# Row products of a transform in two column strips, and a new order of its spectral products, unfolding, signs, sum and inverse rows

## What was changed

The row products of a unit's two parts are split into two matmuls each: the even part (64 stationary columns) onto output partitions 0 to 63 and the odd part (55 columns) onto partitions 64 to 118. The odd part's moving operand is the table shifted by 54 columns, with the cosines repeated at its end, so that its two halves come out swapped, and ScalarE copies all 119 partitions at once. TensorE runs a unit's inverse rows ahead of the column products and computes and signals the odd half first. VectorE unfolds a unit first, and puts the two spectral products between unfolding, signs and sum. The network's second weights are kept once per strip (128 columns rather than 256), with two memsets less.

```diff
@@ -80,7 +80,7 @@
     time, real = slots()
     f = np.arange(H1)
     a = 2.0 * np.pi * ((np.arange(N1)[:, None] * f[None, :]) % N1) / N1
-    dft_rows = np.concatenate([np.cos(a), -np.sin(a)], 1)
+    dft_rows = np.concatenate([np.cos(a), -np.sin(a), np.cos(a)], 1)
     p = 2.0 * np.pi * ((np.arange(H2)[:, None] * np.arange(N2)[None, :]) % N2) / N2
     gap = np.zeros((ODD - H2, N2))
     dft_cols = np.concatenate([np.concatenate([np.cos(p), gap, np.sin(p)], 0),
@@ -211,14 +211,14 @@
     def sem(name):
         return ctx.enter_context(nc.semaphore(name))
 
-    dft_rows = sb("dft_rows_sb", [NP, 2 * H1])
+    dft_rows = sb("dft_rows_sb", [NP, 3 * H1])
     dft_cols = sb("dft_cols_sb", [128, 2 * N2])
     idft_cols = sb("idft_cols_sb", [NP, NSLOT])
     idft_rows = sb("idft_rows_sb", [NP, 2 * N1])
     sign = sb("sign_sb", [NP, NSLOT])
     window = sb("window_sb", [NP, NPOS])
     w1 = sb("w1_sb", [2 * KF, 2 * KF])
-    w2 = sb("w2_sb", [2 * KF, 2 * D])
+    w2 = sb("w2_sb", [2 * KF, D])
     zero = sb("zero_sb", [NB * 128 - ROWS, D])
     X = [sb(f"X{k}", [NP, G, NSLOT]) for k in range(NX)]
     V = [sb(f"V{k}", [NP, G, NSLOT]) for k in range(NX)]
@@ -305,14 +306,14 @@
         sp.dma_start(w1[0:KF, 0:KF], io["w1"]).then_inc(mlp_in, 16)
         sp.dma_start(posT[:, 0:M0 * MC], io["posT"][:, 0:M0 * MC]).then_inc(pos_in[0], 16)
         sp.dma_start(w1[KF:2 * KF, KF:2 * KF], io["w1"]).then_inc(mlp_in, 16)
-        sp.dma_start(w2[0:KF, 0:D], io["w2"]).then_inc(mlp_in, 16)
-        sp.dma_start(w2[KF:2 * KF, D:2 * D], io["w2"]).then_inc(mlp_in, 16)
+        sp.dma_start(w2[0:KF, :], io["w2"]).then_inc(mlp_in, 16)
+        sp.dma_start(w2[KF:2 * KF, :], io["w2"]).then_inc(mlp_in, 16)
         sp.dma_start(window[:], io["window"]).then_inc(mlp_in, 16)
         sp.dma_start(posT[:, M0 * MC:], io["posT"][:, M0 * MC:]).then_inc(pos_in[1], 16)
         for dst, name in ((sign, "sign"), (dft_rows, "dft_rows"), (dft_cols, "dft_cols"),
                           (idft_cols, "idft_cols"), (idft_rows, "idft_rows")):
             sp.dma_start(dst[:], io[name]).then_inc(tables_in, 16)
-        sp.wait_ge(cleared, 7)
+        sp.wait_ge(cleared, 5)
         sp.dma_start(att[1 + ROWS:1 + NB * 128, 0:D], zero[:]).then_inc(tail_out, 16)
 
         def store(c, part):
@@ -368,7 +369,7 @@
             if m == 0:
                 pe.wait_ge(pos_in[0], 16)
                 pe.wait_ge(mlp_in, 16 * 5)
-                pe.wait_ge(cleared, 6)
+                pe.wait_ge(cleared, 4)
             if m == M0:
                 pe.wait_ge(pos_in[1], 16)
             if m >= 2:
@@ -384,7 +385,7 @@
                 for h in range(2):
                     f = slice(h * KF, (h + 1) * KF)
                     mm = nc.tensor.matmul(ps[m % 2][0:N1, h, a * D:(a + 1) * D], hid[m % 2][f, a * N1:(a + 1) * N1],
-                                          w2[f, h * D:(h + 1) * D], start=True, stop=True)
+                                          w2[f, :], start=True, stop=True)
             mm.then_inc(filt_mm, 1)
 
         hidden(0)
@@ -393,8 +394,8 @@
             filt(m)
             if m + 2 < NM:
                 hidden(m + 2)
-        for n in range(WARM_FOLD):
-            nc.tensor.matmul(ps[3][0:N1, 1, 0:2 * D], hid[0][:, 0:N1], w2[:], start=True, stop=True)
+        for n in range(2 * WARM_FOLD):
+            nc.tensor.matmul(ps[3][0:N1, 1, 0:D], hid[0][:, 0:N1], w2[:], start=True, stop=True)
 
         def rows(g):
 
@@ -410,8 +411,11 @@
             p = rows_ps(g)
             for a in range(2):
                 for c in range(G):
-                    mm = nc.tensor.matmul(p[0:KW, a, c * 2 * H1:(c + 1) * 2 * H1], W[g % 2][0:N1, a, c, 0:KW],
-                                          dft_rows[0:N1, :], start=True, stop=True)
+                    f = slice(c * 2 * H1, (c + 1) * 2 * H1)
+                    nc.tensor.matmul(p[0:ODD, a, f], W[g % 2][0:N1, a, c, 0:ODD], dft_rows[0:N1, 0:2 * H1],
+                                     start=True, stop=True)
+                    mm = nc.tensor.matmul(p[ODD:KW, a, f], W[g % 2][0:N1, a, c, ODD:KW], dft_rows[0:N1, H1:3 * H1],
+                                          start=True, stop=True)
             mm.then_inc(rows_mm, 1)
 
         def cols(g):
@@ -447,21 +451,20 @@
                 pe.wait_ge(q_ready, t)
             else:
                 pe.wait_ge(spec_ready, NU)
-            for x in range(2):
+            for x, done in ((1, irows_odd), (0, irows_mm)):
                 z = Z[t % 2][0:2 * H1, :, x * H2:(x + 1) * H2, :].rearrange("p a i c -> p a (i c)")
-                mm = nc.tensor.matmul(ps[3][0:N1, x, 0:W4], idft_rows[0:2 * H1, x * N1:(x + 1) * N1], z,
-                                      start=True, stop=True)
-            mm.then_inc(irows_mm, 1)
+                nc.tensor.matmul(ps[3][0:N1, x, 0:W4], idft_rows[0:2 * H1, x * N1:(x + 1) * N1], z,
+                                 start=True, stop=True).then_inc(done, 1)
 
         pe.wait_ge(tables_in, 16 * 5)
         rows(0)
         rows(1)
         for g in range(NG + 2):
             t = g - NU
+            if 0 <= t - 2 < NT:
+                irows(t - 2)
             if g < NG:
                 cols(g)
-            if 0 <= t - 2 < NT:
-                irows(t - 2)
             if 0 <= t - 1 < NT:
                 icols(t - 1)
             if g + 2 < NG:
@@ -480,12 +483,8 @@
             act.wait_ge(rows_mm, g + 1)
             if g >= 2:
                 act.wait_ge(cols_mm, g - 1)
-            p = rows_ps(g)[:, :, 0:F4]
-            q = p.rearrange("p a (c x f) -> p a c x f", c=G, x=2)
-            nc.scalar.activation(A[g % 2][0:ODD].rearrange("p a c x f -> p a (c x f)"), p[0:ODD], ACT.Copy)
-            for x in range(2):
-                cp = nc.scalar.activation(A[g % 2][ODD:KW, :, :, x, :], q[ODD:KW, :, :, 1 - x, :], ACT.Copy)
-            cp.then_inc(a_ready, 1)
+            nc.scalar.activation(A[g % 2][0:KW].rearrange("p a c x f -> p a (c x f)"),
+                                 rows_ps(g)[0:KW, :, 0:F4], ACT.Copy).then_inc(a_ready, 1)
 
         def keep_spectrum(g):
 
@@ -494,7 +493,7 @@
 
         def after_irows(t):
 
-            act.wait_ge(irows_mm, t + 1)
+            act.wait_ge(irows_odd, t + 1)
             if t >= 2:
                 act.wait_ge(r_ready, t - 1)
             nc.scalar.activation(OD[t % 2], ps[3][0:N1, 1, 0:W4], ACT.Copy).then_inc(odd_ready, 1)
@@ -555,7 +554,7 @@
                     [N1, GP // 2, 2, D]),
                 op=ALU.mult).then_inc(filt_win, 1)
             if m == EARLY:
-                dve.wait_ge(cleared, 6)
+                dve.wait_ge(cleared, 2)
                 dve.wait_ge(filt_win, EARLY + 1)
                 fold_plain(0, KNOWN - H2)
             if m == EARLY + 1:
@@ -602,6 +601,7 @@
         def unfold(t):
 
             dve.wait_ge(odd_ready, t + 1)
+            dve.wait_ge(irows_mm, t + 1)
             for m, op in ((1, ALU.subtract), (0, ALU.add)):
                 last = nc.vector.tensor_tensor(out=ps[3][0:N1, m, 0:W4], in0=ps[3][0:N1, 0, 0:W4],
                                                in1=OD[t % 2], op=op)
@@ -649,12 +649,15 @@
         for t in range(AHEAD):
             fold_odd(t)
         for t in range(NT + 2):
+            if t >= 2:
+                unfold(t - 2)
             if t < NT:
                 times(t, 0)
+            if t >= 2:
+                turn_sign(t - 2)
+            if t < NT:
                 times(t, 1)
             if t >= 2:
-                unfold(t - 2)
-                turn_sign(t - 2)
                 add_halves(t - 2)
             if t < NT:
                 spectrum(t)
@@ -673,10 +676,6 @@
         pool.wait_ge(cleared, 3)
         nc.gpsimd.memset(w1[KF:2 * KF, 0:KF], 0.0).then_inc(cleared, 1)
         pool.wait_ge(cleared, 4)
-        nc.gpsimd.memset(w2[0:KF, D:2 * D], 0.0).then_inc(cleared, 1)
-        pool.wait_ge(cleared, 5)
-        nc.gpsimd.memset(w2[KF:2 * KF, 0:D], 0.0).then_inc(cleared, 1)
-        pool.wait_ge(cleared, 6)
         nc.gpsimd.memset(zero[:], 0.0).then_inc(cleared, 1)
 
         def signed_first(lo, hi):
```

More of the change, by code:

```diff
@@ L281, in attention @@
     z_ready = sem("z_ready")
+    irows_odd = sem("irows_odd")
     irows_mm = sem("irows_mm")
```

## What the kernel has to compute

```python
B, S, D = 2, 11456, 128            # x, v: [B, S, D]; pos_emb: [S, 64]; all float32

def _attn_ref(x, v, pos_emb, w1, w2):
    h_mlp = np.maximum(pos_emb @ w1, 0.0) @ w2
    h_filt = h_mlp * np.exp(-0.01 * np.arange(S))[:, None]
    u = x * v
    L = 2 * S
    y = np.fft.irfft(np.fft.rfft(u, n=L, axis=1) * np.fft.rfft(h_filt, n=L, axis=0)[None], n=L, axis=1)[:, :S, :]
    return (x * y)

def reference(...):
    x = _attn_ref(x, v, pos_emb, w1, w2).reshape(B * S, D)
    x = _moe_ref(x, ...)           # 8 experts of 128 -> 1024 -> 128, each row to one expert, ids by argmax
    return _moe2_ref(x, ...)       # the same form, routed by the cosine to the experts' embeddings
```

## Where the time went without the edit

| | before |
|---|---|
| median of 3 runs | 1880.43 us |
| the profiled execution, its own time | 1881.35 us |
| its span | 1879.5 us |
| TensorE matmuls busy | 1816.0 us (97%) |
| VectorE busy | 1456.1 us (77%) |
| ScalarE busy | 1173.3 us (62%) |
| GpSimd busy | 918.7 us (49%) |
| VectorE busy from 300 to 400 us | 98.94 us of 100 |
| ScalarE busy from 300 to 400 us | 51.08 us of 100 |
| mean granted TensorE clock | 0.98 |

### Profiler output for the unedited kernel

The page is one execution under the profiler, slowest core; times in us unless marked ns, Lnnn a source line. Parts: engine busy times, 40 slices in busy tenths (PEclk is TensorE's granted clock), DMA queues, the critical chain, the costliest instruction groups (busy, mean ns, idle before and its releaser), DMA issues.

```text
span 1879.5 us, 36559 instructions
## 1 busy us (share of the span) xinstructions
PE 1816.0 (97%) x10048; PEld 1444.6 (77%) x10048; DVE 1456.1 (77%) x3289; ACT 1173.3 (62%) x2461; POOL 918.7 (49%) x889
## 2 busy tenths in 40 slices
PE   8999999999988779999999999997999999999998
PEld 5776767767758768888888888876788888888886
DVE  5567999999997677777777777776677777777776
ACT  2885555554534447777777777775566666666665
POOL 2446555555551037777777777774333333333333
PEclk9999999999989979999999999998999999999999
DMA  2003455556865621111111111225211121121221
GB/s 94 1 9 89 109 120 126 123 121 145 183 125 112 132 74 42 47 48 48 46 47 49 47 46 48 49 61 108 63 45 45 45 65 45 45 87 45 84 64 59
DMA packets 233467, 138.26 MB, mean 74 GB/s; under 512 B 142184, under 2 KB 221170, under 8 KB 233250
## 3 DMA queue, kind: packets, MB, share of 16 engines
q1 hardware_dynamic: 211490, 97.46, 22.4%
q0 software_dynamic: 21888, 39.70, 7.6%
HBM read 96.13 MB, written 43.09 MB: 74 GB/s over the span
## 4 chain that ended last, share of the span: by engine, by line
PE 68%; DVE 21%; issue 5%; DMA 2%; POOL 1%; ACT 1%; SPq 1%; POOLq 0%; ACTq 0%; DVEq 0%
PE ps L1581 18%; PE ps L1585 17%; PE ps L1582 17%; DVE POOLED L597 6%; DVE ps L606 3%; PE ps L413 3%; PE ps L426 3%; PE ps L1755 2%; DVE POOLED L642 2%; DVE POOLED L613 2%; DVE POOLED L632 2%; DVE POOLED L630 2%; PE ps L1207 1%; PE ps L2289 1%; PE ps L2267 1%
## 5 line engine op out<-in xcount | busy, mean ns | idle before, releaser
L2503 POOL DMA_INDIRECT out<-moe_o,moe_idx x192 | 187.6, 977 | 383.5 <-DVE moe_o L2428 330.9
L2418 DVE SCALAR_TENSOR_TENSOR moe_h_lo<-ps,moe_h_hi 128x512 fp32r<-128x512 f32 x384 | 259.9, 688 | 120.3 <-ACT moe_h_hi L2352 113.2
L1581 PE MATMUL ps<-moe_x_hi,moe_w_hi 128*128 128x512 f32 x760 | 306.6, 403 | 4.4 <-DVE moe_w_lo L2391 2.2
L1581 PE MATMUL ps<-moe_h_hi,moe_w_hi 128*128 128x512 f32 x760 | 305.2, 402 | 0.0
L1585 PE MATMUL ps<-moe_h_lo,moe_w_hi 128*128 128x512 f32 x760 | 298.0, 392 | 0.7 <-DVE moe_h_lo L1959 0.4
L1585 PE MATMUL ps<-moe_x_lo,moe_w_hi 128*128 128x512 f32 x760 | 298.0, 392 | 0.0
L2352 ACT ACTIVATE moe_h_hi<-ps 128x512 fp32r<-128x512 f32 x384 | 230.0, 599 | 108.4 <-PE ps L1585 100.0
L1582 PE MATMUL ps<-moe_x_hi,moe_w_lo 128*128 128x512 f32 x760 | 296.9, 391 | 0.0
L1582 PE MATMUL ps<-moe_h_hi,moe_w_lo 128*128 128x512 f32 x760 | 296.6, 390 | 0.0
L1959 DVE SCALAR_TENSOR_TENSOR moe_h_lo<-ps,moe_h_hi 128x512 fp32r<-128x512 f32 x376 | 256.8, 689 | 35.1 <-ACT moe_h_hi L1843 28.9
L1843 ACT ACTIVATE moe_h_hi<-ps 128x512 fp32r<-128x512 f32 x376 | 225.7, 604 | 83.0 <-PE ps L1585 68.1
(11 more groups left out here) (257 smaller groups left out, 3206.2 us busy)
## 6 DMA issues: line engine op xcount, KB each, us to landing
moe_x<-rows SPq DMA_DIRECT2D x49, 260.0 KB
X<-in_x SPq DMA_DIRECT2D x64, 192.5 KB, 5.1
V<-in_v SPq DMA_DIRECT2D x64, 192.5 KB, 4.2
XF<-in_xf SPq DMA_DIRECT2D x64, 192.5 KB, 2.6
moe_w_raw<-in_moe_w SPq DMA_DIRECT2D x24, 512.0 KB, 4.3
SPEC<-attention SPq DMA_DIRECT2D x23, 512.0 KB, 7.6
attention<-POOLED SPq DMA_DIRECT2D x48, 220.0 KB
rows<-moe_out,moe_r_idx POOLq DMA_INDIRECT x196
```

The source lines that it names most:

```text
L1581: nc.tensor.matmul(o, hi, m_hi, start=start, stop=False)
L2418: nc.vector.scalar_tensor_tensor(out=h_lo[c][:], in0=ph[c % 4][:], scalar=0.0, in1=h_hi[c][:].bitcast(F32), op0=ALU.max, op1=ALU.subtract) ...
L2503: pool.indirect_dma_start(dst, bass.IndirectOffsetOnAxis(ap=idx[:, a:a + 1].bitcast(U32), axis=0), o[:, a, :], None, bounds_check=last_row ...
```

## Timing with the edit

New time over old: 1.0022, so close to no change.

| | before | after |
|---|---|---|
| median, 10 runs each | 1880.45 us | 1884.89 us |
| span of the profiled execution | 1879.5 us | 1885.2 us |
| TensorE clock granted, mean | 0.980 | 0.981 |
| one filter unit | 3.11 us | 3.26 us |
| one data unit | 6.37 us | 6.40 us |

The kernel after takes 1.0022 times as long as the kernel before (95% interval 1.0014 to 1.0031): 4.4 us more. The two profiled executions show the stages: the transform lost 7.1 us by its last product with x, and the stage behind it gave 3.6 us back.

The account below looks back on a forecast made before the run. TensorE was taken to bound the filter's units and VectorE the data's; 6 to 16 us over 32 units and 0 to 16 us over 64 summed to 6 to 32 us more, likeliest 12: 1892 us, range 1864 to 1920.

Parts of the forecast that it names:

- both terms of the sum: Filter's 32 units, 6 to 16 us more, and data's 64 units, 0 to 16 us more; together 6 to 32 us.
- Strips overlap, and a change of form costs: Row products: two column strips run side by side; each change to or from strips costs 0.2 us, 0.4 us for two.
- the filter's term: Filter's units, bound by TensorE: 0.2 to 0.5 us more each, 6 to 16 us over 32 units.
- the network's own pass: Unchanged filter network's 64-row strips: 32 passes in 1.79 us, 56 ns each, about half of 128 moving columns' time.
- The data's term: Data's units, bound by VectorE at 6.37 us: 0 to 0.25 us more each, 0 to 16 us over 64 units.
- The loop from the sum of halves: Data's units: inverse rows and column products, then VectorE's operations, between one sum and the next; 6.35 us.
- TensorE's own sum: Data's units: TensorE's work per unit, 1.47 + 1.45 + 1.52 + 1.84 to 2.19 = 6.3 to 6.6 us.
- ScalarE's copies off the path: ScalarE's two saved copies, 0.94 us, were said to lie off the path.
- The 0.25 us of waits on VectorE: Data's units: the new order takes away some 0.25 us of VectorE's waits on its own results.

## Review

### Why the prediction had the direction right and the size too large

The forecast was 12 us slower, between 16 us faster and 40 us slower; the kernel came out 4.4 us slower. The steps that failed are the sizes of both terms of the sum. The filter's units were to take 0.2 to 0.5 us more each and took 0.15; the data's units were to take up to 0.25 us more each and took 0.03. Besides, the sum put nothing for the tiles' new place in SBUF.

**The main cause.** The row products in strips make a unit of the filter's stage 0.15 us longer, 31 times over. Strips stream in pairs at 0.092 us, 1.48 us for a unit where the undivided product took 1.66, but a change of the array to strips and back costs 0.33 us. With the order left alone and the tiles kept at their old place in SBUF, strips took 1.0021 times as long as the kernel before (1.0012 to 1.0031), 3.9 us. With the changes of form halved, the filter's units fell from 3.26 to 3.10 us. The share of this cause in the whole depends on where the tiles lie. At the old place strips are 3.9 of 5.8 us and the new order adds 1.9, not clear of noise. At the new place strips add 1.5 us to the third part of the change, the narrower weights and longer table that move the tiles (0.9985 and 0.9993, not clear of noise), and the new order adds 5.5 us to strips (0.9993 and 1.0022, intervals that don't meet), of which the data's units account for 2. The rest is behind the transform, where the profile of the kernel with strips alone has TensorE's clock at full throughout the stage and that of the kernel after has a stretch of 3.4 us at half; that this is the reason was not shown.

**Strips overlap, and a change of form costs.** Right: the forecast read both from the filter network's 64-row strips. The cost was put at 0.4 us and is 0.33. The Trainium skill says in "TensorEngine Tiling (Array Packing)", section "Key Properties", that a change of the tiling mode drains the engine; the loads' idle time of 0.64 us ahead of the first strip, with 0.19 us more for the products ahead of it, agrees.

**The size of the filter's term.** This is the first term that was mis-sized: 6 to 16 us, and measured 0.15 x 31 = 4.7. The forecast added 1.44 to 1.79 us of streaming and 0.4 us for the changes against 1.66 us; measured are 1.48 and 0.33 us. The upper half of the range came from carrying over the 56 ns of a pass from a product with 128 moving columns. Here there are 108, and two strips pass in 0.092 us, 0.046 each: the lower end, 45 ns, was nearly exact. Scaled by columns, 56 x 108 / 128 = 47 ns, the network's own pass would have given the low end alone.

**The data's term.** This is the second: 0 to 16 us, at most 6 of it in the likeliest 12 us of the sum, and measured 0.03 x 62 = 2 us. The loop from the sum of halves through inverse rows, column products and spectral products back to the sum was forecast at 6.35 us and is 6.40, with a stop of 0.19 us on VectorE in every unit, so this mechanism was right. What was too large is TensorE's own sum, put at 6.3 to 6.6 us as a second bound: in the kernel with strips, TensorE's old order and the products around the unfolding, where nothing else held it up, it took 6.26 us. It lay below the loop, and so only the loop's excess over the old 6.37 us counted.

**ScalarE's copies off the path.** Wrong for the new order. With the new order and the old three copies, without strips, the kernel took 1.0059 times as long (1.0046 to 1.0073), 11 us more: the copy of the odd half stood behind them, and unfolding waited up to 0.46 us. With one copy and no strips (which leaves out the odd part's swap) the data's units took 6.40 us rather than 6.41 and 6.66 in turn. So the single copy is what makes the new order bearable, and the swap that it leaves to the shifted table comes with strips. That the copies cost nothing in the forecast did no harm, because the change made both together.

**What the forecast didn't have.** The narrower weights and the longer table by themselves took 0.9985 times as long as the kernel before (0.9976 to 0.9994), 2.2 us less, with no difference in any unit of the transform. They move the tile that the attention's results are stored from, from 32 bytes beyond a multiple of 128 onto one; its stores' packets of 128 bytes take 11.4 ns rather than 16.5, and the hardware queue's packets 20.7% of the engines' time rather than 22.4%. The stage behind the transform, which waits for the last stores, is 3.4 us shorter (72.6 and 76.0 us). Faster stores are not the only way to that: with the kernel before moved by 32 bytes the packets stayed slow (16.6 ns) and the stage was 72.8 us all the same. What goes with its length in every profile is how often TensorE's clock was granted at half there for 3.4 us, behind a wait for stored rows or elsewhere: twice in the kernel before, once in these two. The parts add up to 4.7 + 2 - 2.2 = 4.5 us against 4.4 measured; that they meet so closely is partly luck, since the same sum at the tiles' old place is 6.7 us, where the whole change took 1.0031 times as long (1.0019 to 1.0044), 5.8 us. The place was worth 5 us with strips alone, and with the whole change 1.7 us, not clear of noise. In the profiles the kernel with strips alone has no stretch at half clock in that stage at the new place and two at the old one, and the whole change has one at both. Why the stretches fall so stays open.

**The 0.25 us of waits on VectorE.** Right in size, but the change gave it back through its loop over TensorE. With the first spectral product ahead of unfolding, the second behind it, and the odd fold between signs and sum, TensorE's order left as it was, a unit took 6.13 us rather than 6.37 and the kernel 0.9920 times as long (0.9907 to 0.9934), 14 us less. With the tiles' new place it was 0.9909 (0.9896 to 0.9923), no clear difference.

### What to carry to other kernels

Count the changes of the array's form (0.33 us for one there and back here) before the passes saved (0.18 us in a unit here); putting two units next to each other halved them, and strips then broke even with the undivided product. Operations on one engine that wait for each other are best parted by something independent, but write down the loop through the other engines for each order: the order that put inverse rows and column products between the sum and the next product gave back all that it had won, and one that didn't gained 14 us. When a change alters the size of any tile, compare it also with its tiles at the old addresses, and look at the granted clock of the stages that the change doesn't touch.

### What the runs showed of the hardware that I had not expected

- The place of a tile counts for its transfers. The attention's stores, 94160 packets of 128 bytes, took 11.4 to 11.5 ns each in seven kernels with their tile at a multiple of 128 bytes, and 16.4 to 16.7 ns in eleven with it 32 or 64 bytes beyond one; the hardware queue's packets took 20.1 to 20.9% and 21.9 to 22.8% of the engines' time.
- A stage that the change doesn't touch took 71.2, 72.6 to 74.3, or 75.5 to 76.0 us, as TensorE's clock was granted at half in it for no, one or two stretches of 3.4 us.
- With all even strips ahead of the odd ones a pass took 0.067 us, neither the 0.046 us of strips in turn nor the 0.090 us that 108 columns take at the rate of the full-array column products.
- VectorE's operations with both inputs in SBUF and GpSimd's hold each other up (0.60 to 1.52 us, and 1.12 to 1.42 us). The unit in which they met took 7.03 us, and 6.13 us in an order where operations that read PSUM stand beside GpSimd's.
- The first expert layer's time follows the numbers: with halves left unswapped it took 14 us less, with not one instruction changed in it. A kernel that computes other numbers can be compared here up to the routing alone.
